# Attention and two expert layers in one kernel: q and k split two jobs ahead, scores a slot ahead, and w1's low part made in place by two engines

**Trace summary.** One profiled execution on the slowest core, in us unless ns is written; L12 is line 12 of the kernel. 1 busy time (PEld: TensorE's weight loads), 2 busy tenths in 40 slices (PEclk: granted clock), 3 DMA queues, 4 the chain that ended last, 5 costly groups with the idle time before them and its releaser, 6 DMA issues.

```text
span 983.7 us, 15197 instructions
## 1 busy us (share of the span) xinstructions
PE 941.9 (96%) x5776; PEld 858.7 (87%) x5776; DVE 468.9 (48%) x1054; ACT 406.6 (41%) x912; POOL 202.9 (21%) x293
## 2 busy tenths in 40 slices
PE   3688999999999999999999999999999999999998
PEld 2578899999999999999999888888888888888898
DVE  6689978877666577563323433221122112211222
ACT  4677777766655566543223333211121112111211
POOL 5556554444423324411000000000000000000000
PEclk9999999999999999999999999999999999999999
DMA  3544432222121221100032332100020001000100
GB/s 103 149 158 153 147 97 64 71 77 78 57 86 39 80 69 40 54 9 27 12 134 69 120 97 91 66 21 1 0 72 14 1 1 64 1 1 1 43 1 22
DMA packets 29240, 58.74 MB, mean 60 GB/s; under 512 B 3184, under 2 KB 15568, under 8 KB 29136
## 3 DMA queue, kind: packets, MB, share of 16 engines
q1 hardware_dynamic: 29168, 57.77, 18.6%
HBM read 47.87 MB, written 9.88 MB: 59 GB/s over the span
## 4 chain that ended last, share of the span: by engine, by line
PE 88%; DVE 5%; issue 4%; DMA 1%; POOL 1%; ACT 0%; SPq 0%; POOLq 0%; ACTq 0%; DVEq 0%
PE bank L1129 30%; PE bank L1008 21%; PE bank L1144 15%; PE bank L1027 8%; PE bank L960 5%; PE bank L990 5%; PE bank L976 4%; DVE soft L754 1%; DVE pt_lo L763 1%; DVE h_lo L794 1%; DVE qk_st L726 1%; DVE w_lo L732 1%; DMA cum_dram<-cum_row 0%; DVE qk_st L720 0%; DMA qk_raw<-in_qk 0%
## 5 line engine op out<-in xcount | busy, mean ns | idle before, releaser
L919 DVE TENSOR_TENSOR g_raw<-bank,a_sb 128x512 f32<-128x512 f32 (+1 forms) x60 | 38.3, 639 | 298.5 <-PE bank L1129 298.5
L1008 PE MATMUL bank<-xs_hi,w_hi 128*128 128x256 f32 (+1 forms) x576 | 173.9, 302 | 2.2 <-DVE xs_lo L775 1.5
L1008 PE MATMUL bank<-xs_hi,w_lo 128*128 128x256 f32 (+1 forms) x576 | 170.7, 296 | 0.0
L1008 PE MATMUL bank<-xs_lo,w_hi 128*128 128x256 f32 (+1 forms) x576 | 170.6, 296 | 0.0
L458 POOL TENSOR_SCALAR soft<-soft,rden 128x576 f32<-128x576 f32 (+4 forms) x160 | 102.7, 659 | 236.6 <-DVE rden L740 236.6
L1129 PE MATMUL bank<-y_hi,w2b_hi 128*128 128x512 f32 (+1 forms) x360 | 132.4, 368 | 0.0
L1129 PE MATMUL bank<-y_lo,w2b_hi 128*128 128x512 f32 (+1 forms) x360 | 132.4, 368 | 0.0
L1129 PE MATMUL bank<-y_hi,w2b_lo 128*128 128x512 f32 (+1 forms) x360 | 132.4, 368 | 0.0
L500 ACT ACTIVATE soft<-soft,neg_max 64x576 f32<-64x576 f32 (+4 forms) x160 | 96.1, 601 | 45.8 <-DVE neg_max L754 45.0
L1008 PEld LDWEIGHTS bank<-xs_hi,w_hi 128*128 128x128 f32 x576 | 109.3, 190 | 3.7 <-DVE xs_lo L775 1.7
L665 ACT ACTIVATE a_sb<-bank 128x512 f32<-128x512 f32 (+1 forms) x60 | 33.3, 555 | 188.5 <-PE bank L1129 188.5
(11 more groups left out here) (83 smaller groups left out, 1821.9 us busy)
## 6 DMA issues: line engine op xcount, KB each, us to landing
qk_raw<-in_qk SPq DMA_DIRECT2D x32, 576.0 KB, 3.8
w_raw<-in_w SPq DMA_DIRECT2D x40, 384.0 KB, 3.5
v_raw<-in_v SPq DMA_DIRECT2D x32, 160.0 KB, 2.2
y_raw<-y_dram SPq DMA_DIRECT2D x4, 1024.0 KB, 5.5
outT<-o_stage SPq DMA_DIRECT2D x16, 256.0 KB, 2.0
qk_raw<-in_qk SPq DMA_DIRECT2D x8, 256.0 KB, 3.1
y_dram<-m_tmp SPq DMA_DIRECT2D x8, 160.0 KB, 1.8
y_dram<-h_raw SPq DMA_DIRECT2D x8, 160.0 KB, 1.8
```

The source lines that it names most:

```text
L1008: ins = nc.tensor.matmul(up_ps[g][:, 0:width1(c)], up1_w(w, f, g, kc), x[:, kc, 0:width1(c)], start=(kc == 0 and at == 0), stop=(kc == KC ...
```

**Old kernel.**

| | before |
|---|---|
| median of 3 runs | 985.53 us (985.46 to 985.66) |
| profiled execution, its own time | 985.47 us |
| span of the profile | 983.7 us |
| PE busy | 941.9 us (96%) |
| DVE busy | 468.9 us (48%) |
| ACT busy | 406.6 us (41%) |
| POOL busy | 202.9 us (21%) |

**Computes.**

```python
# attention per (batch, head): B=4, H=8, S=576, D=64
scores = scale * q @ k.T;  cum = cumsum(max(s, 0))
scores = where(causal, -1e9, scores + minimum(-(cum[:, None] - cum[None, :]), 0))
x = softmax(scores) @ v               # -> x: 2304 tokens x 512
# first layer, d_ff 768
h = maximum(maximum(x @ w1, x @ w2), x @ w3);   y = h @ w_out
# second layer, d_ff 1536
out = ((y @ w_a) * (y @ w_b)) @ w_out2
```

**Modification.**

- `upper`, `lower`, `split_q` and `split_k` are done in slots 0 to 7 for job n + 2 (jobs 0 and 1 ahead of slot 0), not at all in slot 8, and from slot 9 for job n + 1 as before. The loads of q and k go one job earlier too.
- In slots 0 to 7 TensorE computes the first two score tiles of job n + 1 behind the transposes of job n - 1 and ahead of its output.
- Load 2 of q and k is issued ahead of the store of `cum_dram`; the wait for that store moves from the start to job 8, and jobs 0 to 7 take their bias rows from `cum_row` in SBUF.
- w1 is loaded whole to `w1_raw`, which lies where `w1_lo` lies (no ring, no wait between pieces). Of each piece of 768 columns VectorE subtracts 512 and POOL 256, in place. The pieces are spread over slots 2, 4 and 6 to 14 instead of 2, 4 and 8 to 14, and loaded a slot earlier.
- The rest renames: `keys(n)`, `batch(c)`, `STAGES`, `first_scores` and general tile counts stand for the same numbers. The output's first columns now begin at the job's first query.

```diff
+def prepared(n):
+
+    return 2 if n < FIRST[0] - 1 else 1
+
+
+def first_scores(n):
+
+    return range(min(2, tile_count(n)))
...
-W1_PIECES = {2: [0], 4: [1], 8: [2, 3], 9: [4, 5], 10: [6, 7], 11: [8, 9], 12: [10, 11], 13: [12, 13], 14: [14, 15]}
+W1_PIECES = {2: [0], 4: [1], 6: [2], 7: [3], 8: [4, 5], 9: [6, 7], 10: [8, 9], 11: [10, 11], 12: [12, 13], 13: [14], 14: [15]}
+
+W1_SHARE = 512
...
             w1_hi = sb("w1_hi", [P, W1_COLS], F32R)
+            with ExitStack() as early:
+
+                w1_raw = early.enter_context(nc.sbuf_tensor("w1_raw", [P, W1_COLS], F32))
             w1_lo = sb("w1_lo", [P, W1_COLS], F32R)
...
-            w1_raw = [sb(f"w1_raw{r}", [P, PIECE], F32) for r in range(2)]
...
+            def load_w1(piece):
+                cols = slice(piece * PIECE, (piece + 1) * PIECE)
+                sp.dma_start(w1_raw[:, cols], w1[:, cols]).then_inc(w1_loaded[piece], 16)
...
+            load_qk(2)
+            load_w1(0)
             sp.dma_start(cum_dram, cum_row[:, :, :].bitcast(F32)).then_inc(cum_stored, 16)
-            sp.wait_ge(cum_stored, 16)
...
             for n in range(N_SLOTS):
-                if live(n + 2):
-                    load_qk(n + 2)
+                if n != FIRST[0] - 1 and live(n + prepared(n) + 1):
+                    load_qk(n + prepared(n) + 1)
                 if live(n + 1):
                     load_v(n + 1)
-                if live(n + 2):
+                if n + 2 < HEADS:
+                    load_bias(n + 2, cum_row[n + 2:n + 3, :, :].bitcast(F32))
+                elif live(n + 2):
+                    if n + 2 == HEADS:
+                        sp.wait_ge(cum_stored, 16)
                     load_bias(n + 2, cum_dram[head(n + 2):head(n + 2) + 1])
-                for piece in W1_PIECES.get(n + 1, []):
-                    load_w1(piece)
+                for piece in W1_PIECES.get(n + 2, []):
+                    if piece > 0:
+                        load_w1(piece)
...
+            def w1_rest_sub(piece):
+                pool.wait_ge(w1_hi_done, piece + 1)
+                cols = slice(piece * PIECE + W1_SHARE, (piece + 1) * PIECE)
+                nc.gpsimd.tensor_tensor(w1_lo[:, cols], w1_raw[:, cols], w1_hi[:, cols].bitcast(F32), ALU.subtract
+                                        ).then_inc(w1_rest_done, 1)
...
             upper(0)
+            upper(1)
...
             for n in range(N_SLOTS):
-                if live(n + 1):
-                    upper(n + 1)
+                if n != FIRST[0] - 1 and live(n + prepared(n)):
+                    upper(n + prepared(n))
                 if live(n):
                     split_v(n)
-                if live(n):
-                    for k in range(len(tiles(n))):
-                        normalise(n, k)
+                for k in range(tile_count(n)):
+                    normalise(n, k)
+                for piece in W1_PIECES.get(n, []):
+                    w1_rest_sub(piece)
...
@@ ScalarE, alone_slot @@
-                lower(n + 1)
                 exp(n, 2)
+                if n < FIRST[0] - 1:
+                    lower(n + 2)
...
@@ VectorE, w1_lo_sub @@
-                cols = slice(piece * PIECE, (piece + 1) * PIECE)
+                cols = slice(piece * PIECE, piece * PIECE + W1_SHARE)
...
@@ VectorE, alone_slot @@
-                split_q(n + 1)
-                split_k(n + 1)
                 reciprocal(n)
+                if n < FIRST[0] - 1:
+                    split_q(n + 2)
+                    split_k(n + 2)
...
@@ TensorE, scores @@
-                if i == QT - 1 or k == 0:
+                if i == QT - 1 or k == 0 and n > 0 and tiles(n - 1)[-1] == QT - 1:
                     need(pe, neg_done, TB[n] + k)
                 else:
                     need(pe, neg_done, TB[n] + k - 1)
...
@@ TensorE, alone_slot @@
                 if tile_count(n) > 2:
                     scores(n, 2)
+                else:
+                    for k in first_scores(n + 1):
+                        scores(n + 1, k)
                 if live(m):
                     output(m)
-                scores(n + 1, 0)
-                scores(n + 1, 1)
+                if tile_count(n) > 2:
+                    for k in first_scores(n + 1):
+                        scores(n + 1, k)
```

More of the change, by code:

```diff
@@ L35 @@
 ZERO = P * (QT - 1)
-N_JOBS = HEADS + N_HEADS
-EARLY_TILES, LATE_TILES = (0, 1), (2, 3, 4)
+STAGES = [(0, 1), (2, 3, 4)]
+PARTIAL = HEADS * len(STAGES)
+N_JOBS = PARTIAL + N_HEADS - HEADS
 def head(n):
-    return n if n < HEADS else n - HEADS
+    return n % HEADS if n < PARTIAL else n - PARTIAL + HEADS
 def tiles(n):
-    if n < HEADS:
-        return EARLY_TILES
-    return LATE_TILES if n < 2 * HEADS else tuple(range(QT))
+    return STAGES[n // HEADS] if n < PARTIAL else tuple(range(QT))
 TB = [sum(len(tiles(x)) for x in range(n)) for n in range(N_JOBS + 1)]
@@ L62, in live, with keys @@
     return 0 <= n < N_JOBS
-N_CH1 = 2 * BATCH
-CHUNK = [((0, SPLIT), (SPLIT, SEQ))[c % 2] for c in range(N_CH1)]
+def keys(n):
+    return KEYS[tiles(n)[-1]]
+CHUNK = [(0, SPLIT), (SPLIT, SEQ)] * BATCH
+N_CH1 = len(CHUNK)
 WIDE = SEQ - SPLIT
@@ L75, with batch @@
 N_SLOTS = FIRST[-1] + 4
-DENSE = 2
+DENSE = len(STAGES)
+def batch(c):
+    return c // 2
 def place(n):
@@ L107, in rest_of @@
     c, e = place(n)
-    return c if c is not None and e == 0 and c in (0, 1, 2, 4, 6) else None
+    return c if c is not None and e == 0 and (c < DENSE or c % 2 == 0) else None
 def ahead_of(n):
@@ L122, in x_job @@
 def x_job(c, kc):
-    return (2 * kc + 1 if c == 0 else 2 * kc + 1 + HEADS * (1 + c // 2))
+    return 2 * kc + 1 + HEADS * (c if c < len(STAGES) else 1 + batch(c))
 def sparse(n):
@@ L259, in program @@
         pv_tmp_done, x_done = sem("pv_tmp_done"), sem("x_done")
-        w1_loaded = [sem(f"w1_loaded{r}") for r in range(2)]
-        w1_hi_done, w1_lo_done = sem("w1_hi_done"), sem("w1_lo_done")
+        w1_loaded = [sem(f"w1_loaded{p}") for p in range(N_P1)]
+        w1_hi_done, w1_lo_done, w1_rest_done = sem("w1_hi_done"), sem("w1_lo_done"), sem("w1_rest_done")
         xs_hi_done, xs_done = sem("xs_hi_done"), sem("xs_done")
@@ L278, in program, with score_at @@
         o_free = [sem(f"o_free{j}") for j in range(KC)]
-        def score_at(i):
+        def score_at(n, i):
+            if len(tiles(n)) == 1:
+                return BANK * (n % 2)
             return PARTED if i == QT - 1 else BANK * (i % 2)
@@ L294, in x_chunk @@
         def x_chunk(c, kc):
-            return x_raw[:, (c // 2 % 2) * KC + kc, CHUNK[c][0]:CHUNK[c][1]]
+            return x_raw[:, (batch(c) % 2) * KC + kc, CHUNK[c][0]:CHUNK[c][1]]
         def up1_w(w, f, g, kc):
@@ L339, in load_qk @@
                 dst, src = qk_raw[x % 2][:, :], qk[head(x), :, :]
-                if x < HEADS:
-                    dst = dst.rearrange("p (a n) -> p a n", a=2)[:, :, 0:SPLIT]
-                    src = src.rearrange("p (a n) -> p a n", a=2)[:, :, 0:SPLIT]
+                if keys(x) < SEQ:
+                    dst = dst.rearrange("p (a n) -> p a n", a=2)[:, :, 0:keys(x)]
+                    src = src.rearrange("p (a n) -> p a n", a=2)[:, :, 0:keys(x)]
                 sp.dma_start(dst, src).then_inc(qk_loaded[x % 2], 16)
@@ L346, in load_v @@
                 need(sp, v_split, x)
-                js = 2 if x < HEADS else QT
+                js = tiles(x)[-1] + 1
                 sp.dma_start(v_raw[:, 0:js, :], v[head(x), :, 0:js * DH].rearrange("p (j d) -> p j d", d=DH)
@@ L353, in load_bias @@
                 st = qk_st[x % 2]
-                keys, (q0, q1) = KEYS[tiles(x)[-1]], queries(x)
-                q0 = min(q0, QUERY[tiles(x)[-1]])
+                q0, q1 = queries(x)
                 sp.dma_start(st[0:4, 2, q0:q1].bitcast(F32), src[:, 0:4, q0:q1]).then_inc(bias_loaded[x % 2], 16)
-                sp.dma_start(st[0:4, 3, 0:keys].bitcast(F32), src[:, 2:6, 0:keys]).then_inc(bias_loaded[x % 2], 16)
+                sp.dma_start(st[0:4, 3, 0:keys(x)].bitcast(F32), src[:, 2:6, 0:keys(x)]).then_inc(bias_loaded[x % 2], 16)
             load_qk(0)
@@ L366, in _ @@
                 load_bias(x, cum_row[x:x + 1, :, :].bitcast(F32))
+            load_qk(2)
+            load_w1(0)
             sp.dma_start(cum_dram, cum_row[:, :, :].bitcast(F32)).then_inc(cum_stored, 16)
-            sp.wait_ge(cum_stored, 16)
             def store_y(c, j):
-                b = c // 2
+                b = batch(c)
                 sp.wait_ge(y_copied, KC * c + j + 1)
@@ L374, in store_y @@
                              ).then_inc(y_free[j], 16)
[L376 to L379, removed]
             def load_y(c):
@@ L403, in _ @@
                     for j in range(KC):
-                        sp.wait_ge(y_free[j], 16 * 2)
+                        sp.wait_ge(y_free[j], 16 * len(STAGES))
                     load_y(0)
@@ L447, in upper @@
                 need(pool, score_done, TB[max(x - 1, 0)])
-                cols = SPLIT if x < HEADS else SEQ
+                cols = keys(x)
```

(71 more changed lines are left out.)

**Predicted.** Up to about 46 us a loop through four engines bounds the lone slots, until 113 us VectorE, then TensorE. Gains 2 + 2.5 + 2.5 + 4 = 11 us, less half a microsecond for POOL, gave 975.0 us, range 970.5 to 980.5.

**Effect.** About level: a run takes 0.32% less time than it did.

The changed kernel takes 982.56 us (median of 7 runs, 982.0 to 982.89) beside 985.58 us (985.41 to 986.0) for the kernel before: a ratio of 0.9968, 95% interval 0.9958 to 0.9979. That is 3.0 us where 10.5 had been forecast. The profiled executions span 981.1 and 983.7 us.

The account below looks back on a forecast made before the run.

Parts of the forecast that it names:

- The term for w1: Slots with w1 pieces: pairs 0.65 us shorter on VectorE, slots now with one piece gain up to 1.0 us; 4 us.
- The term for the start: At the start: third q and k load issued some 3.5 us sooner, moving only the second output; 2 us won.
- The term for the slots of attention alone: Lone slots: scores one slot ahead end ScalarE's idle time, about 4.0 us a slot instead of 4.5; 2.5 us.
- The adverse way I had named: Lone slots: bias waits 1.2 us longer each (+9 us), POOL delays normalised tiles; about 988 us; slower: 0.03.
- The term for the last slot of attention alone: Last lone slot: two splits of 0.49 and 0.75 us leave it and its scores stand ready; 2.5 us.

**Why the prediction was wrong.**

The forecast was 975.0 us (970.5 to 980.5); 982.56 us were measured, faster as forecast, but by 3.0 us instead of 10.5. The main cause of this outcome: the slots that hold attention alone run faster (2.1 us between the outputs of jobs 1 and 5, 1.4 us up to that of job 8), mostly because scores are computed ahead of the output, and the part of w1's subtraction that went to POOL, on which most of an expected 4 us rested, gave nothing as a whole. With that share put back on VectorE the kernel takes 982.47 us, the same; with POOL's share left out altogether, so that the low part of a third of w1 is never computed, it takes 979.00 us. So taking the share off VectorE saves 3.5 us, and doing it on POOL costs as much: about 1.5 us is one wait for the last piece (981.09 us with that piece alone back on VectorE), and the other 2.1 us come from the share of the pieces before it, which lengthens what VectorE does beside POOL.

- **The term for w1 (4 us) failed.** The step said that 256 of 768 columns less make each pair of subtractions 0.65 us shorter and TensorE's idle time before the output shrinks by as much. The pair did get 0.53 us shorter (2.13 to 1.60 us). But POOL's two pieces (1.77 us) now stand ahead of its copies and its split of v, so that these meet other work of VectorE: VectorE's split of k, 0.76 us alone, took 0.87 or 1.41 us beside POOL's subtraction of v. The subtraction for h, which used to meet POOL's copy and took 0.95 or 1.35 us, got shorter (0.55 or 0.94 us), but behind it VectorE now waited 0.45 us a slot for ScalarE. The outputs of jobs 8 to 12 stayed 9.49 us apart; with POOL's share left out they came 8.98 us apart and the split of k took 0.76 us again. The Trainium skill, "SBUF — State Buffer", section "Who interferes with whom", says that a VectorE instruction with two SBUF inputs contends with a GpSimd (POOL) instruction that reads SBUF, that one with at most one SBUF input outside the 2-port modes does not, and that the shared ports are an exclusive lock. By that rule the trace agrees: the split of k, begun 0.08 us behind POOL's subtraction, ended 0.61 us after it, and in the kernel before, the operation that reads scores from PSUM (64 x 576) took its usual 0.76 us beside POOL's subtraction of v.
- **A wait was not looked for.** The first down product needs every piece of w1. The forecast gave the last two slots, which now have one piece each, 0.9 us each; the one gained 0.47 us, the other lost 0.86 us, as TensorE idled 1.13 us until POOL had ended the sixteenth piece. With only that piece on VectorE the gap went from 10.17 to 8.80 us and the kernel to 981.09 us. With every piece whole on VectorE the two slots took 9.03 and 8.80 us, 0.5 us less each than before the change, so what they gain comes from having one piece instead of two and not from the share.
- **The term for the start (2 us) had the wrong sign, by the second output: 0.57 us lost.** The step was that the earlier load of job 2 delays nothing but itself, because only ScalarE must copy it before the next exponentials. The same preparation stands in POOL's list before the first normalisation and in VectorE's before the minimum of job 1: POOL sat 4.98 us for the load, and the first output came 2.9 us later. With the three engines' lists put in the other order the first output came 0.9 us and the second 0.5 us sooner than that, and the kernel took 981.71 us; the rest hangs on transfers: with the bias rows of job 2 ahead of the next loads the first output came at 16.64 us, but the second at 23.66 us, and the kernel took 982.98 us, 1.3 us more than without that edit.
- **The term for the slots of attention alone (2.5 us, periods of 4.0 us) was about right in size, less so in its reason.** Four periods took 15.89 us instead of 17.98, 3.97 us in the mean. ScalarE's idle time before the exponentials went in most of them. The forecast put all of it down to scores one slot ahead; with the scores put back behind the output the periods were 4.22 us and not 4.5, and the kernel took 984.54 us. So the order gives 2.0 us of the 3.0 in all and about half of the shorter period; the other half comes from the rest of the change, most likely from splitting q and k two jobs ahead.
- **The adverse way I had named did happen in part.** Scores ahead of the output wait for bias transfers, 6.2 us in all. It had been priced at 9 us. The order of the scores that causes these waits won 2.0 us even so; what the waits cost by themselves no run shows.
- **The term for the last slot of attention alone (2.5 us, for two splits that leave it and scores that stand ready) was too large.** From the output of job 5 to that of job 8 it was 1.43 us, and in the profile of the kernel that differs only in the sixteenth piece of w1, with the same instructions up to there, only 0.5 us (24.24 us instead of 24.76). The splits of the wide jobs did not vanish, they moved: the stretch from the output of job 5 to that of job 6 grew by 1.20 us (with a wait of 1.5 us for a bias transfer), the next two shrank by 1.64 and 0.99 us. With the scores put back behind the output the stretch took 24.71 us, so taking the splits out of the last of these slots won nothing there that can be told from the spread. Slots 6 and 7 also got a piece of w1 each that they did not have, to which the sum gave no price: in slot 6 VectorE subtracts it for 0.77 us right ahead of the scores' minimum, and ScalarE idles 1.05 us for that minimum.

What stays open is how short the start could be: neither order of the transfers that was run reached both an early first and an early second output. No run kept POOL's share and moved it behind the split of v, which would show the price of the collisions by themselves.

**What to carry to other kernels.**

Before work is moved between VectorE and POOL, look in the timeline at which of VectorE's operations read two operands from SBUF and what POOL does at that moment: count the moved work on both engines, and ask what the rest of POOL's list will then meet. The Trainium skill, "Perfetto Trace Analysis", section "Optimizing Scalar/DVE Operations", warns that moving work between these two might not help; the runs agree for the whole share, 982.47 us without it and 982.56 us with it. Part of it did help: with the piece that TensorE waits for kept on VectorE, sharing the other fifteen gave 981.09 us. When work is prepared further ahead, go through the list of every engine that does it: at the start each of them now waits for a load that nothing needs yet, and the last user of a moved piece may wait for the slower engine.

**What the runs showed of the hardware.**

Even a POOL operation with one input (the copy of the upper half of q and k, 64 x 1152, 1.32 us) holds up VectorE's subtraction of two SBUF operands. The subtraction for h (128 x 256 elements) took 0.41 us at its shortest, and 1.35 us when it began 0.23 us behind that copy's start; it ended 0.26 us after the copy's end. POOL can be the one that is held up too: in the changed kernel the 0.41 us were measured beside such a copy, begun 0.06 us earlier by the profile, and the copy took 1.48 us instead of 1.15.

VectorE's operation on scores in PSUM (64 x 576) took 0.76 us in the mean both before and after the change, though what POOL does beside it differs.

A bias transfer held the queue that issues it for 0.57 to 0.76 us where its source was the row in SBUF, and for 0.27 to 0.34 us where it was the copy in DRAM (one of 0.73 us apart). The change moved the bias rows of jobs 2 to 7 from the second kind to the first, at a stage where transfers wait for one another; no run shows what that costs.
